# Local attention in 32-query blocks: keys as one string, values kept once per window with a ones column, division after the weighing

**Trace summary.** The page is one execution under the profiler, slowest core; times in us unless marked ns, Lnnn a source line. Parts: engine busy times, 40 slices in busy tenths (PEclk is TensorE's granted clock), DMA queues, the critical chain, the costliest instruction groups (busy, mean ns, idle before and its releaser), DMA issues. The chain is left out here.

```text
span 670.0 us, 13940 instructions
## 1 busy us (share of the span) xinstructions
PE 621.6 (93%) x4812; PEld 499.8 (75%) x4812; DVE 336.8 (50%) x1112; ACT 295.8 (44%) x845; POOL 168.1 (25%) x276
## 2 busy tenths in 40 slices
PE   4988998999899789979998998989999999999998
PEld 3665665666578469759768876879889898898987
DVE  4646565657643543571573575576344363443512
ACT  2666666667653642552553453543141231412301
POOL 2467444444533740330321423110000000000000
PEclk9979999999999989999999997999999999999999
DMA  5783434352002110000000000310000000000000
GB/s 131 167 186 78 103 81 96 88 121 57 2 1 79 65 32 1 1 1 0 0 0 1 17 1 1 112 32 17 31 0 31 16 16 31 0 31 16 17 32 16
DMA packets 80140, 28.64 MB, mean 43 GB/s; under 512 B 75104, under 2 KB 75104, under 8 KB 80096
## 3 DMA queue, kind: packets, MB, share of 16 engines
q1 hardware_dynamic: 80096, 28.08, 16.5%
HBM read 23.61 MB, written 4.46 MB: 42 GB/s over the span
## 5 line engine op out<-in xcount | busy, mean ns | idle before, releaser
L1454 ACT ACTIVATE square<-ps_H 128x512 f32<-128x512 f32 (+1 forms) x36 | 20.6, 575 | 142.0 <-PE ps_H L46 139.9
L44 PE MATMUL ps_H<-XH,w_kL 128*128 128x256 f32 (+1 forms) x288 | 81.5, 283 | 1.2 <-ACT square L1454 1.2
L320 POOL TENSOR_TENSOR probs<-probs,rinv 128x448 f32<-128x448 f32 x64 | 60.9, 952 | 82.3 <-DVE rinv L606 82.3
L45 PE MATMUL ps_H<-XL,w_kH 128*128 128x256 f32 (+1 forms) x288 | 81.1, 281 | 0.0
L514 ACT ACTIVATE probs<-probs,nmax 128x224 f32<-128x224 f32 x128 | 60.8, 476 | 45.5 <-DVE nmax L590 44.8
L46 PE MATMUL ps_H<-XH,w_kH 128*128 128x256 f32 (+1 forms) x288 | 80.9, 281 | 0.0
L590 DVE CUSTOM_DVE_ANT_0 probs<-ps_S,mask 128x224 f32<-128x224 f32 x128 | 44.6, 386 | 50.0 <-issue 49.6
L44 PEld LDWEIGHTS ps_H<-XH,w_kL 128*128 128x128 f32 x288 | 54.8, 190 | 2.2 <-ACT square L1454 1.4
L45 PEld LDWEIGHTS ps_H<-XL,w_kH 128*128 128x128 f32 x288 | 54.9, 191 | 0.4
L44 PE MATMUL ps_V<-w_vH,HL 128*128 128x512 f32 x136 | 53.1, 391 | 1.8 <-DVE HL L1506 1.8
L46 PEld LDWEIGHTS ps_H<-XH,w_kH 128*128 128x128 f32 x288 | 54.8, 190 | 0.0
(11 more groups left out here) (247 smaller groups left out, 1593.3 us busy)
## 6 DMA issues: line engine op xcount, KB each, us to landing
out_dram<-gate SPq DMA_DIRECT2D x17, 256.0 KB, 2.0
QKn<-in_k_l_dram SPq DMA_DIRECT2D x32, 128.0 KB, 2.7
QKn<-in_q_l_dram SPq DMA_DIRECT2D x32, 128.0 KB, 2.8
VA<-in_v_l_dram SPq DMA_DIRECT2D x24, 128.0 KB, 2.6
raw_b<-in_moe_w_k_dram SPq DMA_DIRECT2D x8, 256.0 KB, 2.9
VB<-in_v_l_dram SPq DMA_DIRECT2D x24, 64.0 KB, 2.3
raw_c<-in_moe_w_v_dram SPq DMA_DIRECT2D x6, 256.0 KB, 2.7
VB<-in_v_g_dram SPq DMA_DIRECT2D x32, 32.0 KB, 2.0
```

The lines of the kernel that those rows point to most:

```text
L44: nc.tensor.matmul(out, al, bh, start=(starts and k == 0), stop=False)
L45: nc.tensor.matmul(out, ah, bl, start=False, stop=False)
L320: nc.gpsimd.tensor_tensor(pr, pr, rinv[:, slot, :].unsqueeze(2).to_broadcast([P, 2, W]), ALU.mult).then_inc(scaled, 1)
```

**Old kernel.**

| what | us |
|---|---|
| median of 3 runs | 669.42 |
| the profiled execution, its own time | 671.74 |
| its span in the trace | 670.00 |
| granted TensorE clock, mean over the span | 0.977 |
| TensorE matmul busy / weight loads busy | 621.6 / 499.8 |
| VectorE / ScalarE / GpSimd busy | 336.8 / 295.8 / 168.1 |

**Computes.**

```
B, H, SL, SG, DH = 4, 8, 512, 32, 64        # batches, heads, local and global tokens, head size
k_all, v_all = concat([k_g, k_l]), concat([v_g, v_l])
out_g = softmax(q_g @ k_all.T / 8) @ v_all                      # 32 global queries, 544 keys
s_ll  = where(|i - j| <= 32, q_l @ k_l.T / 8, -1e9)             # band of 65 keys
out_l = softmax(concat([q_l @ k_g.T / 8, s_ll])) @ v_all        # 32 global keys, then the band
x     = concat([out_g, out_l])                                  # [4, 8, 544, 64]
```

**Modification.** A local unit is now 256 queries of one pair, in eight blocks of 32 queries. Each block is multiplied with its own window of 128 keys: the blocks' 96 band keys and the 32 global ones. A half has four local units and two for the global queries (the second is only the rest of the first), `UH, UB = 6, 12`. Lags are 1 for the exponentials, 3 for the transposes, 4 for the weighing and the division, 6 for turning the result back.

- Keys are one string of 22 blocks of 32, in which the global block is repeated every fourth place; a window is 128 keys in a row. Two copies make it in place of four, and GpSimd one in place of two.
- Scores: 16 matmuls of 64 partitions, 32 queries, 128 keys, at eight different places in the array.
- VectorE adds the mask and takes the maxima over the keys in two instructions for all four score tiles; the exponentials are four, of 128 keys, without a sum. GpSimd's scaling is gone.
- Four transposes a unit, that is for 256 queries in place of 128. ScalarE alone copies them out.
- Weighing: 16 matmuls with the turned probabilities as the stationary operand (128 keys, 32 queries) and a window of values as the moving one, 64 features and a column of ones, whose result is the sum. The result is [queries x features].
- VectorE divides (`norm`), TensorE turns back with two transposes (`turn_back`), and ScalarE copies 256 columns (`keep_out`).
- Values are kept in `VW`, 14 windows a half. Eleven loads a half from HBM bring five of them and a rest, then, after a wait for these, six copies from SBUF to SBUF make the others.
- The masks are set up by 30 small VectorE copies and two memsets before its first unit.

The diff, cut to its core:

```diff
-    UH, UB = 9, 18
-    W = 224
-    BAND = 192
+    UH, UB = 6, 12
+    NW, VD = 14, DH + 1
+    STRING = 22 * SG
+    def window(s):
+        c, kind = divmod(min(max(s, 1), 14) - 1, 3)
+        return 4 * c + (0, 2, 3)[kind], (0, 5, 10)[kind] + c
-        G_AT = {6: (0, 1), 14: (1, 0)}
-        K_AT = {2: (0, 1), 7: (0, 2), 11: (0, 3), 15: (1, 0)}
-        Q_AT = {3: (0, 1), 8: (0, 2), 12: (0, 3), 16: (1, 0)}
+        X_SPLIT_AT = (3, 5, 7, 9)
+        SPLIT_FROM = 6
+        G_AT = {3: (0, 1), 9: (1, 0)}
+        K_AT = {0: (0, 1), 4: (0, 2), 6: (0, 3), 10: (1, 0)}
+        Q_AT = {1: (0, 1), 5: (0, 2), 7: (0, 3), 11: (1, 0)}
+        TURN, WEIGH, BACK = 3, 4, 6
...
             @block.sync
+                def load_v(b, hf):
...
                     if due(b, 0):
                         sp.wait_ge(weighed, UB * b - UB + UH * hf + UH)
+                    for c in range(5):
+                        sp.dma_start(VW[0:SG, hf, c, :, 0:DH], vg_h[h, :, :]...).then_inc(v_loaded[hf], 16)
+                        sp.dma_start(VW[SG:P, hf, c, :, 0:DH], vl_h[h, 96 * c:96 * c + 96, :]...).then_inc(v_loaded[hf], 16)
+                    sp.dma_start(VW[96:P, hf, 9, :, 0:DH], vl_h[h, SL - SG:SL, :]...).then_inc(v_loaded[hf], 16)
+                def copy_v(b, hf):
+                    sp.wait_ge(pool_set, POOL_SET)
+                    sp.wait_ge(v_loaded[hf], 16 * V_LOADS * (b + 1))
+                    for to, n, w, count, at, src in ((0, 64, 5, 5, 64, 0), (64, 32, 5, 5, 0, 0), (96, 32, 5, 4, 32, 1),
+                                                     (0, 32, 10, 4, 96, 0), (32, 32, 10, 4, 0, 0), (64, 64, 10, 4, 32, 1)):
+                        sp.dma_start(VW[to:to + n, hf, w:w + count, :, :],
+                                     VW[at:at + n, hf, src:src + count, :, :]).then_inc(v_copied[hf], 16)
...
+                    load_qk(b, 0)
+                    load_qk(b, 1)
+                    load_v(b, 0)
+                    copy_v(b, 0)
+                    load_v(b, 1)
+                    copy_v(b, 1)
...
             @block.tensor
+                def scores(b, u):
+                    for n in range(2):
+                        for k in range(4):
+                            s = 4 * (2 * t + n) + k
+                            at = SG * window(s)[0]
+                            for r in range(2):
+                                rows = slice(64 * r, 64 * r + 64)
+                                last = nc.tensor.matmul(ps_S[SG * k:SG * k + SG, r, P * n:P * n + P],
+                                                        QT[rows, pair % 2, SG * s:SG * s + SG], KS[rows, pair, at:at + P],
+                                                        start=True, stop=True)
...
+                def weigh(b, u):
+                    for r in range(2):
+                        for n in range(2):
+                            at = VD * (2 * r + n)
+                            for k in range(4):
+                                w = window(4 * (2 * t + n) + k)[1]
+                                last = nc.tensor.matmul(out[SG * k:SG * k + SG, at:at + VD],
+                                                        PTs[:, u % 2, 2 * r + n, SG * k:SG * k + SG],
+                                                        VW[:, hf, w, 2 * (pair % 2) + r, :], start=True, stop=True)
...
                 def step(b, i):
                     turn_at(b, i, G_AT, turn_global)
-                    stage(b, i, 3, turn_probs)
+                    stage(b, i, TURN, turn_probs)
                     turn_at(b, i, K_AT, turn_keys)
-                    stage(b, i, 4, weigh)
                     turn_at(b, i, Q_AT, turn_queries)
+                    stage(b, i, BACK, turn_back)
+                    if i < UB:
+                        scores_ready(b, i)          # waits for added(i - 1)
+                    stage(b, i, WEIGH, weigh)
                     if i < UB:
                         scores(b, i)
...
             @block.scalar
+                    for r in range(2):
+                        for n in range(2):
+                            pr, at = probs[:, place(u), r, n, :], 2 * r + n
+                            last = nc.scalar.activation(pr, pr, ACT.Exp, bias=nmax[:, place(u), at:at + 1])
...
             @block.vector
+                    nc.vector.tensor_tensor(pr, ps_S[:, :, 0:2 * P]..., mask[:, 2 * t:2 * t + 2, :, :]..., ALU.add).then_inc(added, 1)
+                    dve.wait_ge(added, 10 * b + scores_to(u) + 1)
+                    nc.vector.tensor_reduce(nmax[:, place(u), :], pr..., AX.X, ALU.max, negate=True).then_inc(maxed, 1)
+                def norm(b, u):
...
+                    nc.vector.tensor_scalar(den[:, k, :]..., out[:, :, :, DH], EPS, None, ALU.add).then_inc(part_den, 1)
+                    nc.vector.reciprocal(rinv[:, k, :], den[:, k, :]).then_inc(inverted, 1)
+                    nc.vector.tensor_tensor(xn[:, k, :, :]..., out[:, :, :, 0:DH], rinv[:, k, :]..., ALU.mult).then_inc(normed, 1)
```

More of the change, by code:

```diff
@@ L246, in load @@
[L246 to L260, removed]
+                    for c in range(5):
+                        sp.dma_start(VW[0:SG, hf, c, :, 0:DH], vg_h[h, :, :].rearrange("h p d -> p h d")).then_inc(v_loaded[hf], 16)
+                        sp.dma_start(VW[SG:P, hf, c, :, 0:DH],
+                                     vl_h[h, 96 * c:96 * c + 96, :].rearrange("h p d -> p h d")).then_inc(v_loaded[hf], 16)
@@ L335, in _ @@
                 turn_at(0, -1, K_AT, keys_global)
-                run(pool, step, 1)
+                run(pool, step, 0)
             @block.tensor
             def _(pe):
-                def clear(out):
-                    nc.tensor.matmul(out, identb[:], mask[:, 1, BAND:W], start=True, stop=True)
                 def turn_global(b, hf):
@@ L347, in turn_global @@
                         pe.wait_ge(q_kept, 4 * b + 2 * hf)
-                    clear(ps_T[:, 0:SG])
+                    nc.tensor.matmul(ps_T[:, 0:SG], identb[:], zerob[:], start=True, stop=True)
                     for kind in range(2):
@@ new lines, in weigh @@
+                    if v < 5 and due(b, results_to(u) - 1):
+                        pe.wait_ge(normed, 10 * b + results_to(u) - 1)
+                    out = ps_O[:, results_to(u) % 2, :]
+                    if v >= 4:
+                        for n, c in enumerate(range(4) if v == 4 else (4, 5)):
+                            for h in range(4):
+                                last = nc.tensor.matmul(out[SG * h:SG * h + SG, 0:VD], PTs[:, u % 2, n, SG * h:SG * h + SG],
+                                                        VW[:, hf, c if c < 5 else 9, h, :], start=(c == 0), stop=(c == 5))
@@ L437, in weigh @@
                         last.then_inc(weighed, 1)
                         return
-                    if i == 0 and due(b, pair - 1):
-                        pe.wait_ge(o_kept, 4 * b + pair - 1)
-                    for n, V in enumerate((VA, VB)):
-                        for r in range(2):
-                            last = nc.tensor.matmul(ps_O[64 * r:64 * r + 64, pair % 2, P * i:P * i + P],
-                                                    V[:, hf, i, 2 * (pair % 2) + r, :], pt[:, 2 * r + n, :],
-                                                    start=(n == 0), stop=(n == 1))
@@ new lines, in weigh, with turn_back @@
+                    last.then_inc(weighed, 1)
+                def turn_back(b, u):
+                    hf, v, pair, t = parts(u)
+                    if v == 4:
+                        return
+                    pe.wait_ge(normed, 10 * b + results_to(u) + 1)
+                    if due(b, results_to(u)):
+                        pe.wait_ge(x_kept, 10 * b + results_to(u))
+                    for n in range(2 if v < 4 else 1):
+                        last = nc.tensor.transpose(ps_X[:, P * n:P * n + P], xn[:, results_to(u) % 2, n, :], ident[:])
+                    last.then_inc(x_turned, 1)
```

400 lines of the change are left out of this document (204 added, 196 removed).

**Effect.** Change in run time: -2.6%.

The kernel after takes 652.5 us (median of four runs, 649.59 to 655.85) against 669.7 before: ratio 0.974, interval 0.969 to 0.979. The forecast was 643.0 us, the range 626 to 668. The direction and the price of TensorE's groups were right, the time was forecast 9.5 us too short. The profiled execution took 655.85, with a span of 654.1 and a granted clock of 0.955.

A forecast was written before the change was run, and what follows sets the result against it. TensorE was taken to bound the attention stage. Six halves and splits -28.9 us, batch 0 +0.5, tail +2.0: -26.4 from 671.7 gives 645.3 profiled, 643.0 median; range 626 to 668.

The forecast's parts named there:

- TensorE's price of a unit: Local attention unit: scores 0.63, weighing 0.63, transposes 0.58 and 0.26, sum 2.1 us against 3.5 before.
- the rounds of columns: Scores two rounds of two 0.107 us passes, weighing four rounds of two 0.054 us passes: 0.43 us each, plus 0.2.
- Rival 3: TensorE takes instructions at a limited rate, midway 26 ns each: a half 3 us longer, 661 us; chance 0.13.
- The step and the half: Attention stage: 2.3 us a step, four steps 9.2, a half 16.4, with waits 17.0 us.
- the extras: Added to a half's 9.2 us of steps: keys and queries 2.6, global units' steps 2.6 and 1.5, global keys 0.5.
- the splits of x: Batch 3: four splits of 0.7 us, no longer free, raising six halves from 102.0 to 104.8 us.
- The loads, costed at nothing: SyncE's queue: 54 issues of 0.55 us and two waits of 2.2, 34 us a batch, no cost in the forecast.
- Rival 2: SyncE's queue: issues of 0.6 us and waits of 3, 38 us a batch, +12, 655 us; chance 0.15.
- Batch 0: First batch: ScalarE idles some 10 us for experts' weights, global maxima start at about 58 us; no gain, +0.5 us.
- The tail: End of the attention stage, 11.7 us before: six steps of lag in place of four, +2.0 us.
- the 645.3: Forecast time of the profiled execution: 671.7 less 26.4 us; the median was put 2.3 lower, at 643.0.
- The clock: TensorE's granted clock stays at 1.00 outside ScalarE's weight wait; at half clock TensorE's 14.0 us would be over 20.

The follow-up runs named there:

- e4: Kernel after with scores and weighing matmuls reordered so products of one array place follow one another: 655.3 us, ratio 0.972 to 0.981 to before.
- e1: Kernel after without loading or copying values in batches 1 to 3, batch 0's weighed again (result not valid): 632.7 us.
- e2: Kernel after with value loads kept but the 12 SBUF copies a batch left out after batch 0 (result not valid): 635.0 us.
- e7: Kernel after with the 12 value copies a batch issued from GpSimd's queue instead of SyncE's, same bytes: 647.8 us.
- e14: Kernel after with three value strings, values first, weights after batch 1's values, copies on GpSimd's queue, three of six per half as GpSimd products: 635.0 us.

**Why the prediction was right in its sign and 9.5 us off.**

- **TensorE's price of a unit: right in size.** Places that work side by side were extended from two to eight; 0.59 and 0.60 us for the 0.63 worked out. The run e4 added a condition: neighbours in the order must be at different places. That the rounds of columns make up the time, as the sum has it, is not shown: 32 records handed out at 18 ns each would give the same for either group. The rule of independent tiles (the Trainium skill, TensorEngine Tiling, Key Properties) agrees with this trace up to eight places. Rival 3's floor of about 25 ns from start to start (the Trainium skill, TensorE: Matmul & The Clock Gate, Back-to-back issue gap) does not hold between places: 32 records in 0.59 us are 18 ns each.
- **The step and the half: 1.7 us too slow.** Without the value loads and copies a half is 15.3 us, for 17.0. The path (scores, mask addition, weighing) was put one after the other at 2.3 us a step and the extras added to it; measured, TensorE is busy 13.9 of 15.3, within 0.1 of its sum of 14.0, and the extras fit into the gaps, the splits of x too. Six halves are 90.7 us in e1 for the 104.8 of the forecast: 14.1 us in its favour.
- **The loads, costed at nothing: the step that failed.** Six halves took 108.9 where e1 shows 90.7, so the loads and copies cost 18.2, and e2 puts all of it on the 12 copies a batch. The forecast put the queue at 34 us a batch against 34 us of halves; both were off, in opposite ways: 35 to 42 against 30.6. A half that is faster than forecast made the misjudged queue dearer, as it leaves less to hide it behind. Six copies are issued in 4.03 us (0.67 each, for 0.55 taken), and some issues take longer still (two loads 2.24 us at 98.72, for 0.94 to 1.01). Net of the 14.1, six halves came to 108.9 for 104.8: +4.1. So it is luck, in part, that the time came out within 10 us: two errors of 14 and 18 us stood against each other. Rival 2 had the queue's price right (38 us a batch), and its 655 is nearer to the result than the forecast; it should have been the first case, since the sum of 34 us in the forecast left no room for a faster half.
- **Batch 0: +4.1.** The global unit came at 62.2 for 58. ScalarE's wait was named, and its place, but it was 15.4 us for 10: the weights were issued from 35.16 to 44.7 in place of 28.2 to 38.1 and landed at 47.6. It is the same term, the price of the copies and loads ahead of them in the queue. The set-up of the masks took 2.8 us (7.99 to 10.78), nearly all of it inside a wait: the first unit started at 12.21 for 12.03 before.
- **The tail:** 14.1 us (171.1 to 185.2) for 13.7. With +1.9 us in what follows (468.9 for 467.0 to the end of the span, less than the executions differ) the four terms make the 10.5 us by which the profiled execution is above the 645.3.
- **The clock** was said to stay at 1.00 outside the wait. It fell to 0.88 in the halves that wait for loads and was at 1.00 in every half of e1 after batch 0, so this is the loads and copies again, not a miss of its own.

**What to carry to other kernels.**

When a change takes a third off the engines' time, price the queues at the new pace, not the old: a transfer that hid behind 22 us need not hide behind 15. List for each queue its issues, its waits in order and the bytes behind them, and set the sum against the new length of the loop; then look at what is next, for here the issuing, the DMA engines and, it seems, GpSimd's order came one behind the other, each within 10 us. And moving a visible stall is worth little while the thing that sets the pace is upstream of it.

**What the runs showed of the hardware.**

- Small fp32 matmuls at eight places of the array overlap at 18 ns a record, but only in an order that changes place: four products in a row at one place made the weighing 1.31 us for 0.60, or 41 ns a record.
- Copies inside SBUF by DMA are not cheap for the DMA engines: from 60 to 170 us, e2's 8.67 MB, all loads, took 35.1% of the 16 engines, and the kernel after, with copies among its 15.41 MB, 61.2%, which is the same per byte. Issuing from GpSimd's queue took 0.50 us each (six in 3.02) for 0.67 on SyncE's, and in e7, while copies ran, a pair of SyncE's own issues took up to 3.4 us for 0.94 to 1.02.
- GpSimd's products took 2.35 us for 64 x 1300 and for 32 x 1300 fp32, and 1.92 for 32 x 1040: the partitions cost nothing, the columns do. VectorE's 128 x 512 addition stayed at 0.69 us in that run. But one minimum of 128 x 1, on two operands in SBUF, took 2.07 us for 0.16 when it began 0.3 us into a product of GpSimd's (99.27 in e14), and ended with it.
